# Who waits for the last scatters: the SyncE queue by flags of blocks, or GpSimd by a table of counts

**Trace summary.** How to read it: one execution, slowest core, us unless ns; L and a number is a source line. 1 busy time by engine, 2 the same in 40 slices (tenths; PEclk the granted TensorE clock), 3 DMA queues, 4 the chain that set the end, 5 groups by cost and what they waited for, 6 DMA issues and landing times.

```text
span 1087.0 us, 19443 instructions
## 1 busy us (share of the span) xinstructions
PE 1029.1 (95%) x5925; PEld 843.3 (78%) x5926; DVE 710.4 (65%) x745; ACT 535.8 (49%) x850; POOL 690.8 (64%) x505
## 2 busy tenths in 40 slices
PE   5889999999999999999999999579999999999995
PEld 5667778888888888888888887558888888888884
DVE  5899997878777877888788875843534435344221
ACT  2666566557655765485558666122423324334211
POOL 3689779887987898789878999323414234244111
PEclk9899989999999999999999999589999999999998
DMA  9511111121112111211101005235516052450100
GB/s 339 191 40 73 44 39 40 39 73 45 39 39 77 39 39 39 77 39 39 41 36 39 1 1 194 78 110 193 177 42 193 26 193 91 141 193 29 40 28 16
DMA packets 29816, 87.20 MB, mean 80 GB/s; under 512 B 4300, under 2 KB 4428, under 8 KB 27216
## 3 DMA queue, kind: packets, MB, share of 16 engines
q1 hardware_dynamic: 21440, 67.82, 17.6%
q0 software_dynamic: 4880, 12.59, 3.4%
q10 hardware_dynamic: 3456, 6.29, 1.5%
HBM read 76.20 MB, written 13.89 MB: 83 GB/s over the span
## 4 chain that ended last, share of the span: by engine, by line
PE 83%; DVE 8%; POOL 3%; issue 2%; ACT 2%; DMA 1%; SPq 0%; ACTq 0%; DVEq 0%; POOLq 0%
PE bank L549 21%; PE bank L682 15%; PE bank L704 15%; PE bank L559 14%; PE bank L563 7%; DVE work L1076 3%; PE bank L691 2%; PE bank L487 2%; PE bank L518 2%; PE bank L588 1%; PE bank L666 1%; PE bank L514 1%; PE bank L526 1%; POOL work L928 1%; DVE work L1086 1%
## 5 line engine op out<-in xcount | busy, mean ns | idle before, releaser
L1076 DVE RECIPROCAL work<-work 128x256 f32<-128x256 f32 x192 | 328.5, 1731 | 46.4 <-POOL work L928 46.4
L928 POOL TENSOR_TENSOR work<-work 128x512 f32<-128x512 f32 x96 | 143.3, 1492 | 62.6 <-ACT work L762 62.4
L559 PE MATMUL bank<-wout_hi,g_hi 128*128 128x512 f32 x384 | 156.7, 408 | 1.0 <-issue 1.0
L988 POOL DMA_INDIRECT out<-e_y_sb,slot_token x29 | 29.7, 1023 | 192.9 <-ACT e_y_sb L880 191.8
L559 PE MATMUL bank<-wout_lo,g_hi 128*128 128x512 f32 x384 | 151.3, 394 | 0.0
L940 POOL TENSOR_TENSOR g_lo<-work,g_hi 128x512 fp32r<-128x512 f32 x96 | 128.6, 1339 | 23.4 <-ACT g_hi L777 23.4
L777 ACT CAST g_hi<-work 128x512 fp32r<-128x512 f32 x96 | 59.9, 624 | 158.8 <-DVE work L1086 158.8
L933 POOL TENSOR_TENSOR work<-work 128x512 f32<-128x512 f32 x96 | 131.5, 1370 | 8.8 <-ACT work L770 7.6
L936 POOL TENSOR_TENSOR work<-work 128x512 f32<-128x512 f32 x96 | 130.0, 1354 | 7.5
L682 PE MATMUL bank<-w_parts,x_hi 128*128 x464 | 123.3, 398 | 2.9 <-DVE x_lo L1272 2.9
L704 PE MATMUL bank<-w_parts,h_hi 128*128 x464 | 118.1, 396 | 2.3 <-DVE h_lo L1279 2.3
(11 more groups left out here) (147 smaller groups left out, 1698.9 us busy)
## 6 DMA issues: line engine op xcount, KB each, us to landing
raw<-in_moe_w SPq DMA_DIRECT2D x16, 2048.0 KB, 8.5
att<-in_heads SPq DMA_DIRECT2D x20, 1024.0 KB, 4.8
x_scratch<-tile_rows ACTq DMA_DIRECT2D x24, 256.0 KB, 2.2
win_raw<-in_moe_w_in SPq DMA_DIRECT2D x8, 512.0 KB, 11.4
wout_raw<-in_moe_w_out SPq DMA_DIRECT2D x8, 512.0 KB, 13.8
first_att<-in_heads SPq DMA_DIRECT2D x6, 512.0 KB, 9.3
att<-in_heads SPq DMA_DIRECT2D x2, 512.0 KB, 5.6
rows<-x_scratch,slot_token POOLq DMA_INDIRECT x32, 3.4
```

Source lines behind the costliest of these rows:

```text
L559: nc.tensor.matmul(acc[c][:], g_hi[:, f % 2, c * P:(c + 1) * P], wt[:, f, :], start=(f == 0 and n == 0), stop=False)
L928: nc.gpsimd.tensor_tensor(h_den[:, s], h_den[:, s], h_q2[:, s], ALU.add).then_inc(den_ready, 1)
L1076: nc.vector.reciprocal(den, den).then_inc(recip_done, 1)
```

**Old kernel.**

- time, median of 3 runs (lowest to highest): 1084.42 us (1083.35 to 1084.75)
- time of the profiled execution: 1088.84 us
- its span: 1087.0 us
- PE busy: 1029.1 us (95%)
- DVE busy: 710.4 us (65%)
- ACT busy: 535.8 us (49%)
- POOL busy: 690.8 us (64%)
- mean granted TensorE clock: 0.971 of full speed
- chain that ended last, by engine: PE 83%, DVE 8%, POOL 3%, issue 2%, ACT 2%, DMA 1%
- GpSimd scatters run: 29

**Reference program.**

```python
attn_out = _attn_ref(q, k, v)                 # decayed linear attention, 4 x 8 heads x 768 x 64
x = attn_out.transpose(0, 2, 1, 3).reshape(B * S, H * D)       # 3072 tokens x 512
h = x @ w_in; P, Q = a[0] + a[1]*h + a[2]*h*h + a[3]*h*h*h, 1 + abs(b[0])*abs(h) + abs(b[1])*h*h
x = (P / (Q + 1e-06)) @ w_out                 # dense layer, rational activation
logits = x @ w_gate + modality_bias[modality_id]
e_idx = argmax(logits, axis=1)                # one of 8 experts per token
probs = exp(logits - max); probs /= probs.sum() + 1e-09
for e in range(8):
    mask = e_idx == e
    out[mask] = probs[mask, e] * (maximum(x[mask] @ w1[e], 0) @ w2[e])
```

**Change tried.** The table of counts `halves`, the two tiles behind it and the five VectorE instructions that computed it are dropped, as are the four register loads and four waits on GpSimd that used it. Instead the SyncE queue, once it has started the last load of an expert's weights, waits for `table_ready`, reads the seven flags of the blocks 24 to 30 into registers, and then waits for the transfers of each used block in turn, by constants. It, not GpSimd, then raises `all_stored`, for which no engine waits.

```diff
@@ load_experts is followed by, on SyncE
+            def block_stored(j):
+                sp.wait_ge(e_out[j % 2], 16 * (j // 2 + 1))
+                if j + 3 <= BLOCKS:
+                    sp.wait_ge(rows_in[(j + 3) % 2], 16 * ((j + 3) // 2 + 1))
+
+            sp.wait_ge(table_ready, 1)
+            used = [of_block(sp, used_of, j, 1) for j in range(TILES, BLOCKS)]
+            for j in (TILES - 2, TILES - 1):
+                block_stored(j)
+            for j in range(TILES, BLOCKS):
+                with sp.If(used[j - TILES] > 0):
+                    block_stored(j)
+            sp.sem_inc(all_stored, 1)
@@ GpSimd, after its last block
-            counts = [pool.value_load(halves[0:1, n:n + 1], min_val=TILES // 2, max_val=16) for n in range(4)]
-            for s, count in zip((*e_out, *rows_in), counts):
-                pool.wait_ge(s, 16 * count)
-            pool.sem_inc(all_stored, 1)
@@ VectorE, in the routing stage
             step(nc.vector.tensor_tensor(used_of[:], C("iota32"), ends[:, E - 1:E].to_broadcast([P, 32]), ALU.is_lt))
 
-            done(nc.vector.tensor_scalar(r_halves[:, 0:2], ends[:, E - 1:E].to_broadcast([P, 2]), 0.0, None, ALU.add))
-            done(nc.vector.tensor_scalar(r_halves[:, 2:4], r_halves[:, 0:2], 3.0, 32.0, ALU.add, ALU.min))
-            done(nc.vector.tensor_scalar(r_halves[:, 0:4:2], r_halves[:, 0:4:2], 1.0, None, ALU.add))
-            done(nc.vector.tensor_copy(r_halves_i[:], r_halves[:]))
-            step(nc.vector.tensor_scalar(halves[:], r_halves_i[:], 1, None, ALU.logical_shift_right))
 
             dve.wait_ge(ranks_ready, 1)
```

More of the change, by code:

```diff
@@ L111, in rational_moe_kernel @@
         used_of = sb("used_of", [P, 32], I32)
-        halves = sb("halves", [P, 4], I32)
         bias_sb = sb("bias_sb", [P, TILES, E])
@@ L330, in rational_moe_kernel @@
         r_opens = sb("r_opens", [P, 32], F32, routing)
-        r_halves = sb("r_halves", [P, 4], F32, routing)
-        r_halves_i = sb("r_halves_i", [P, 4], I32, routing)
         routing.close()
```

**Estimate beforehand.** VectorE's small instructions were taken to bound the routing stage, TensorE the expert stage, and GpSimd's loads after the last landing the end. 0.9 + 0.5 = 1.4 us, from 1084.4 to 1083.0 us, range 1081.0 to 1084.8.

**After the run.** New time over old: 0.9964, so close to no change.

| | before | after |
|---|---|---|
| time, median (lowest to highest), 15 runs each in the same rounds | 1085.89 us (1083.35 to 1090.59) | 1083.25 us (1081.33 to 1084.30) |
| ratio after to before | | 0.9964, 95% interval 0.9952 to 0.9975 |
| span of the profiled execution | 1087.0 us | 1080.7 us |

The kernel is 0.36% faster. At 1086 us the ratio is a gain of 3.9 us (2.7 to 5.2); the medians differ by 2.6 us. The two profiled spans differ by 6.3 us, which is more than the ratio says, and has to be taken apart by stage.

A forecast was written before the change was run, and what follows sets the result against it.

The forecast's parts named there:

- The routing stage: Between the flags and the ranks, five dropped VectorE instructions fill the chain from 694.10 to 695.00; all behind comes 0.9 us earlier.
- The blocks in between: Expert stage between routing and the end: TensorE sets the pace, and the change adds nothing there.
- The feared stall of some 3 us: After the landing, SyncE's first-run waits and skipped blocks stall at branches, ending at 1086.5 us; slower by over 0.2% had 0.07.
- the end of the sum: After the last scatter: GpSimd's loads no longer outlast the landing, SyncE's branches are added, closing work stays fixed; 0.5 us gained.
- fixed closing work of all engines: From the end of the waits to the end of the span at 1087.0: 5.5 us taken as unchanged.
- the 0.8 us by which GpSimd's loads outlasted the landing: At the end, GpSimd's waits finish near 1081.5, some 0.8 us after the data land near 1080.7.
- SyncE's branches: After the landing, SyncE takes two branches over unused blocks, estimated at 0.3 us.
- closing work that is GpSimd's own: At the end, closing begins where GpSimd comes free: up to 2.5 us gained instead of 0.5, time near 1081 us.

**Why the prediction was right in place and too small in size.**

The measured cause of the gain: GpSimd ends the program with a DRAIN of its own (the instruction with which an engine's sequencer closes), 5.06 us long, behind which all other engines wait at the end. Before the change it started 4.0 us after the last scatter's start, since GpSimd first loaded four counts and waited for the landing; now it starts 1.1 us after it and lies beside the landing, while SyncE waits. That shortens the end from 9.26 to 6.42 us, 2.84 us. The routing stage gives another 0.88 us. Together they are 3.7 us; the times say 3.9 us by the ratio to the kernel before (0.9964, 0.9952 to 0.9975) and 2.6 us by the medians.

- The routing stage was forecast at 0.9 us, from five VectorE instructions that filled the chain from 694.10 to 695.00 with TensorE's part long ready. That was right: the routing stage went from 21.49 to 20.61 us. With the five instructions moved to where VectorE is idle and the old waiting kept, it took 20.60 us; with them put back and the new waiting kept, their 0.90 us returned and the stage took 21.66 us.
- The blocks in between were forecast not to change, with TensorE setting their pace. Right: 371.10 us before, 371.18 us after, from the table's last instruction to the last scatter.
- SyncE was forecast to be through its waits at the landing and two branches later, near 3.3 us after the scatter's start. It was at 3.5 us (1077.8, with the scatter at 1074.28). The feared stall of some 3 us at the branches over unused blocks did not come.
- The step that failed is the end of the sum: that the 5.5 us from the last wait to the end of the span are fixed closing work of all engines, so that only the 0.8 us by which GpSimd's loads outlasted the landing could be gained, less SyncE's branches, 0.5 us in all. It measured 2.84 us. Those 5.5 us were for the most part one instruction of GpSimd alone, 5062 ns in all six profiles, whether it started 1.1 us or 4.0 us after the scatter. With only a wait for the landing put back on GpSimd the end took 8.94 us and the kernel stood at 0.9984 of the kernel before; with only four register loads put back, 8.80 us and 0.9985. In both, SyncE was through its last wait no later than with the whole change, and GpSimd at most 0.2 us behind it, so that by the forecast's picture neither would have cost more than that.
- The forecast had named this case, closing work that is GpSimd's own and begins where it comes free, priced it at up to 2.5 us in place of 0.5 and a time near 1081 us, and given too little weight to it: a gain of more than 0.2% got a chance of 0.28. The "up to 2.5 us" counted from GpSimd's being free near 1079 to the end of its waits near 1081.5; the 2.84 us that were measured are the same term. The instruction stands in the trace of the kernel before, under the line at which all engines close, with its start (1081.7) and length, while the other engines' there are 1.7 us long or shorter and had ended by 1078.2: that points to GpSimd's own closing, though only the runs show that it moves with GpSimd. The busy rows and the chain of waits don't show it, since DRAINs aren't counted as busy and the chain ends at the last scatter.
- The predicted time of 1083.0 us lies close to the 1083.25 us that were measured, but partly by luck. The forecast went from 1084.4 us down by 1.4 us; in the rounds in which the two kernels ran side by side the kernel before stood at 1085.89 us, 1.5 us higher, and the gain was 2.6 us by the medians and 3.7 us by the stages. The higher start and the larger gain nearly cancelled.

The two profiled spans, 1087.0 and 1080.7 us, overstate the change by 2.6 us. That part lies ahead of the routing stage, where both kernels have the same instructions, and most of it arises in two places where TensorE's granted clock was at its lower level of 1.2 GHz. The windows of the trace (stretch in us, its length and busy time with instructions of PE, PEld, DVE, ACT, POOL, then granted clock, DMA share, GB/s) show three stretches before:

```profile
60.00:80.00 20.00, 19.16 (x126) 15.44 (x127) 19.86 (x18) 11.15 (x18) 15.26 (x12) 0.91 0.14 54
130.00:150.00 20.00, 15.31 (x55) 11.59 (x54) 19.76 (x22) 10.47 (x18) 11.29 (x9) 0.83 0.00 0
...
680.00:682.00 2.00, 2.00 (x11) 2.00 (x11) 0.17 (x1) 0.00 (x0) 1.53 (x1) 0.50 0.00 0
```

and after:

```profile
60.00:80.00 20.00, 19.32 (x134) 15.73 (x135) 19.86 (x18) 11.28 (x18) 15.26 (x12) 1.00 0.15 54
130.00:150.00 20.00, 14.97 (x59) 11.60 (x58) 19.76 (x22) 10.63 (x19) 11.26 (x9) 0.91 0.00 0
...
680.00:682.00 2.00, 0.16 (x1) 0.07 (x1) 1.60 (x9) 0.57 (x2) 1.60 (x4) 0.50 0.28 45
```

The lower clock between 60 and 80 us cost the kernel before nothing: VectorE, which is busy for 19.86 of the 20 us in either, began the same instruction at 119.88 before and at 119.70 after. Between 130 and 150 us TensorE was at its lower level for some 7 us before and some 3.5 us after (an estimate from 20 us at 0.83 and at 0.91, with 0.50 as the lower level), and of VectorE's instructions the one that began at 181.18 before began at 180.03 after. The kernel before was 1.15 us behind from there on, and 1.35 us behind at the last 32 matmuls of TensorE ahead of the routing stage, those that make the last logits (by the chain of waits, first before, then after):

```profile
677.71 5.13 PE bank L632 x32
```

```profile
676.36 3.82 PE bank L643 x32
```

The clock fell near 680 us in both. After, these matmuls ended at 680.18 and were all but done by then; before, they had 3 us to go at 0.50, and took 1.31 us longer in all. So a start that was 1.35 us late became a routing stage that was 2.66 us late.

Why the clock was down for longer between 130 and 150 us in the one profile isn't shown. Of the six profiles the three of kernels with the table's five VectorE instructions have 0.83 there and the three without them 0.91, though the instructions stand more than 500 us further on; and those 32 matmuls took more than 5 us in the two kernels with the old waiting (5.13 and 5.34) and 3.75 to 3.82 us in the four with the new. With one profile of each kernel neither can be told from chance, so this part isn't counted for the change.

What also stays open is what GpSimd does in those 5.06 us, and whether a kernel that gives it no transfers, or fewer, has a shorter DRAIN. Neither was tried.

**What to carry to other kernels.**

Look at the closing instructions of each engine, not only at the last data: the program ends when the slowest engine has closed, and here GpSimd takes 5.06 us to close after its last instruction. So let another engine, one whose closing is short (SyncE, 7 ns), wait for the last transfers, and give GpSimd nothing behind its last piece of work, neither a wait nor a register load. When two such things lie beside each other, taking away only one gives little (0.3 to 0.5 us of 2.84 here). Two register loads, for the flags of unused blocks, are still there after the change; they run beside the last scatter, and GpSimd's DRAIN starts 0.2 us behind the scatter's end, so little more can be had from them. Scalars that only the end of the program needs don't belong in a row of small dependent instructions on the chain, where each costs some 0.2 us.

**What the hardware showed that was not expected.**

The DRAIN at the end differs by engine by nearly three orders of magnitude: 7 ns on SyncE, 47 to 52 ns on VectorE, 80 or 81 ns on ScalarE, 1580 to 1660 ns on TensorE and 5062 ns on GpSimd, the last the same to the nanosecond in six profiles. The Trainium skill, "VectorE: DVE Perf Modes", in the section "The DRAIN you can't avoid", tells of DRAINs of about 12 ns, constant on all five engines, that come from the preamble and postamble. The ones here are put down to a line of the kernel itself, at the end of its block, so they may be of another kind; only SyncE's 7 ns is of that size. The Trainium skill, "Perfetto Trace Analysis", in the section "Sequencer-only Instruction (DRAIN, etc)", says that the reported duration of such an instruction starts only when its semaphores are met. By that the 5062 ns are no wait for a semaphore. Nor are they a wait for the transfer: their length did not change when the landing of the last scatter moved from 1 us before the DRAIN's start to 2 us behind it.

Four register loads in a row on GpSimd, each of 0.28 or 0.29 us by its own duration with one of 0.5 us among them, cost 2.38 us of program time together, about 0.6 us each.
